# A fused DFT and two-layer MLP kernel: the order of its first loads, the way of one broadcast, and the place of one weight split

### Which function is being tuned?

```python
def reference(x, moe_w_in, moe_w_out, moe2_w_in, moe2_w_out, moe2_alpha):
    X = np.fft.fft(np.fft.fft(x, axis=1), axis=2).real   # x: (2, 3008, 256), f32
    x = X.reshape(6016, 256)
    h = x @ moe_w_in                                     # (256, 2048)
    x = (h * (1.0 / (1.0 + np.exp(-h)))) @ moe_w_out     # (2048, 256)
    h = x @ moe2_w_in                                    # (256, 2048)
    g = np.maximum(h, 0.0) + moe2_alpha * np.minimum(h, 0.0)
    return g @ moe2_w_out                                # (2048, 256)
```

### Which lines change?

- The first x tile and the small `x_half` are loaded ahead of everything else, and the other loads are reordered.
- The eight pieces of `ab` are made in the order of `A_JOBS`, the piece k in PSUM bank k; VectorE folds the first x tile before the first `ab` remainder, and the store of `a_line` waits for five remainders and not for eight.
- The first chunk's middle-feature row is no longer sent through memory: TensorE multiplies it by a row of ones into a PSUM bank (`spread_n0`), and ScalarE copies that to `n_all0`. The doubled a (`two_a`) and this come behind the transform of block 2.
- The first pair of the second output weights is split at the layers' boundary ahead of the first relu, and each other pair one step earlier.

```diff
@@ -36,6 +36,8 @@
 SLOTS = 4
+A_JOBS = [(1, 0), (1, 1), (1, 2), (0, 0), (1, 3), (0, 1), (0, 2), (0, 3)]
+N_ROW_JOBS = 5
 JOB_AFTER = {1: "n", 24: "t1p", 25: "t1q", 26: "t2", 27: "t3"}
@@ -84,7 +86,8 @@
         nfold2 = at("nfold2", XS_AT + 10432, [P, NT, 2], F32)
-        assert XS_AT + 10496 <= STAGE_AT
+        ones = at("ones", XS_AT + 10496, [P, P], F32R)
+        assert XS_AT + 11008 <= STAGE_AT
@@ -259,7 +262,7 @@
-        A2_BANK = 6
+        A2_BANK, N0_BANK = 7, 6
@@ -295,8 +298,8 @@
             STAGED_AT[32 + 2 * (i - WI2_ITEM)] = [i]
-        for i in range(WO2_ITEM, len(items)):
-            STAGED_AT[STEPS1 + i - WO2_ITEM] = [i]
+        for i in range(WO2_ITEM + 1, len(items)):
+            STAGED_AT[STEPS1 + i - WO2_ITEM - 1] = [i]
@@ -347,19 +350,19 @@
+            sp.dma_start(x_half_sb[:, :, :, :], x_half).then_inc(half_in, 16)
+            load_x(0)
             sp.dma_start(mt[:, :, :], feat_dft).then_inc(mt_in, 16)
             load_w(0)
-            sp.dma_start(x_half_sb[:, :, :, :], x_half).then_inc(half_in, 16)
             load_w(1)
-            load_x(0)
             load_w(2)
+            load_x(1)
             load_w(3)
             load_t1(0)
-            load_x(1)
+            load_x(2)
+            load_t1(1)
+            load_t1(2)
             sp.dma_start(alpha_sb[:, :], alpha_cols).then_inc(alpha_in, 16)
-            load_t1(1)
-            load_x(2)
-            load_t1(2)
             sp.dma_start(t2_sb[:, :, :], t2).then_inc(t2_in, 16)
@@ -406,16 +409,16 @@
-            def feature(fb):
-                if fb == 0:
+            def feature(k):
+                m, fb = A_JOBS[k]
+                if k == 0:
                     pe.wait_ge(mt_in, 16)
                 pe.wait_ge(w_in[fb], 16)
-                for m in range(2):
-                    for j in range(2):
-                        ins = pe.matmul(ps[:, 2 * fb + m, :], mt[:, j, m * P:(m + 1) * P],
-                                        w_sb[:, j, fb * 512:(fb + 1) * 512], start=j == 0, stop=j == 1)
-                    ins.then_inc(a_pe, 1)
+                for j in range(2):
+                    ins = pe.matmul(ps[:, k, :], mt[:, j, m * P:(m + 1) * P],
+                                    w_sb[:, j, fb * 512:(fb + 1) * 512], start=j == 0, stop=j == 1)
+                ins.then_inc(a_pe, 1)
@@ -426,6 +429,15 @@
                 ins.then_inc(a2_pe, 1)
+            def spread_n0():
+                pe.wait_ge(ones_done, 1)
+                pe.wait_ge(ab_lo, N0_BANK + 1)
+                pe.wait_ge(t1_lo, 2)
+                for i in range(2):
+                    ins = pe.matmul(ps[:, N0_BANK, 0:N], ones[0:1, :], pq[0:1, 0, 2 + i, :], start=i == 0, stop=i == 1)
+                ins.then_inc(n0_pe, 1)
@@ -550,8 +562,8 @@
-            for fb in range(4):
-                feature(fb)
+            for k in range(len(A_JOBS)):
+                feature(k)
             for q in range(QT):
@@ -561,15 +573,17 @@
                             transform1(0, s, blk, q)
-            two_a()
             pe.wait_ge(fold, FOLDS * QT)
-            pe.wait_ge(ab_lo, 8)
+            pe.wait_ge(ab_lo, 6)
             pe.wait_ge(t2_in, 16)
             for s in "pq":
                 transform23(2, 0, s)
+            two_a()
+            spread_n0()
             first1(0)
             first1(1)
             pe.wait_ge(a2_done, 1)
+            pe.wait_ge(n_done, 1)
             pe.wait_ge(t3_in, 16)
@@ -631,19 +645,20 @@
             act.activation(spare[:, 0:1], spare[:, 1:2], ACT.Silu)
-            for fb in range(4):
-                for m in range(2):
-                    act.wait_ge(a_pe, 2 * fb + m + 1)
-                    act.copy(ab[:, m, 0, fb * 512:(fb + 1) * 512], ps[:, 2 * fb + m, :]).then_inc(ab_hi, 1)
+            for k, (m, fb) in enumerate(A_JOBS):
+                act.wait_ge(a_pe, k + 1)
+                act.copy(ab[:, m, 0, fb * 512:(fb + 1) * 512], ps[:, k, :]).then_inc(ab_hi, 1)
             act.wait_ge(sign_done, 1)
             t1_copy(0, "p")
             t1_copy(0, "q")
             t1_round(0, "p")
             t1_round(0, "q")
+            t23_round(2, 0, "p")
+            t23_round(2, 0, "q")
             act.wait_ge(a2_pe, 1)
             act.copy(a2[:, :], ps[:, A2_BANK, 0:NF]).then_inc(a2_done, 1)
-            t23_round(2, 0, "p")
-            t23_round(2, 0, "q")
+            act.wait_ge(n0_pe, 1)
+            act.copy(n_all0[:, :], ps[:, N0_BANK, 0:N]).then_inc(n_done, 1)
             split_hi(0)
@@ -726,6 +741,7 @@
             silu(STEPS1 - 1)
+            split_hi(WO2_ITEM)
             for g in range(STEPS1, STEPS):
@@ -743,13 +759,13 @@
         def _(dve):
-            def ab_low(fb):
-                for m in range(2):
-                    dve.wait_ge(ab_hi, 2 * fb + m + 1)
-                    cols = slice(fb * 512, (fb + 1) * 512)
-                    dve.tensor_tensor(ab[:, m, 1, cols], ps[:, 2 * fb + m, :], ab[:, m, 0, cols].bitcast(F32),
-                                      ALU.subtract).then_inc(ab_lo, 1)
+            def ab_low(k):
+                m, fb = A_JOBS[k]
+                dve.wait_ge(ab_hi, k + 1)
+                cols = slice(fb * 512, (fb + 1) * 512)
+                dve.tensor_tensor(ab[:, m, 1, cols], ps[:, k, :], ab[:, m, 0, cols].bitcast(F32),
+                                  ALU.subtract).then_inc(ab_lo, 1)
@@ -872,14 +888,18 @@
             dve.memset(n_sign[0:1, :], 1.0).then_inc(sign_done, 1)
-            ab_low(0)
+            dve.memset(ones[0:1, :].bitcast(F32), 1.0).then_inc(ones_done, 1)
             fold_n()
             fold_x(0)
+            ab_low(0)
             ab_low(1)
             ab_low(2)
             fold_x(1)
-            ab_low(3)
+            for k in range(3, 6):
+                ab_low(k)
             fold_x(2)
+            ab_low(6)
+            ab_low(7)
             dve.wait_ge(alpha_in, 16)
@@ -952,7 +972,7 @@
-                pool.wait_ge(n_in if c else n0_in, 16 * max(c, 1))
+                pool.wait_ge(n_in, 16 * c)
                 if c >= 2:
@@ -963,22 +983,17 @@
             pool.dma_start(eye2[0:NF, :], two_eye).then_inc(eye_in, 16)
-            pool.wait_ge(ab_lo, 8)
+            pool.wait_ge(ab_lo, N_ROW_JOBS)
             pool.dma_start(a_line, ab[0:1, 1, :, :].bitcast(F32)).then_inc(a_out, 16)
             pool.wait_ge(a_out, 16)
             pool.dma_start(a_rows[0:NF, :, :].bitcast(F32),
                            a_line.rearrange("a i (f d) -> (a f) i d", d=P)).then_inc(a_in, 16)
-            pool.wait_ge(t1_lo, 2)
-            for i in range(2):
-                pool.dma_start(n_rows[0:1, i * N:(i + 1) * N], pq[0:1, 0, 2 + i, :].bitcast(F32)).then_inc(n0_out, 16)
-            pool.wait_ge(n0_out, 32)
-            pool.dma_start(n_parts[:, :, :].rearrange("p a t -> p (a t)"),
-                           n_rows[0:1, :].broadcast_to([P, 2 * N])).then_inc(n0_in, 16)
-            add_n(0)
             split_lo(0)
             for g in range(STEPS):
                 if g == STEPS1 - NF // 2:
                     split_xs_lo(0)
+                if g == STEPS1:
+                    split_lo(WO2_ITEM)
                 pool.wait_ge(gh_done, g + 1)
```

More of the change, by code:

```diff
@@ L169, in build @@
         t23_lo = sem("t23_lo")
-        n0_out = sem("n0_out")
-        n0_in = sem("n0_in")
+        ones_done = sem("ones_done")
+        n0_pe = sem("n0_pe")
         n_out = sem("n_out")
```

### Where does the old version spend its time?

The page is one execution under the profiler, slowest core; times in us unless marked ns, Lnnn a source line. Parts: engine busy times, 40 slices in busy tenths (PEclk is TensorE's granted clock), DMA queues, the critical chain, the costliest instruction groups (busy, mean ns, idle before and its releaser), DMA issues.

```text
span 983.0 us, 10723 instructions
## 1 busy us (share of the span) xinstructions
PE 961.4 (98%) x4190; PEld 784.3 (80%) x4190; DVE 431.1 (44%) x603; ACT 575.4 (59%) x680; POOL 497.3 (51%) x244
## 2 busy tenths in 40 slices
PE   7789999999999999999989999999999999999998
PEld 3467886788888888878878888888888888888887
DVE  5568994654544544553543232323323232232321
ACT  2266664676665666666655556565565656556554
POOL 0169553368756555565665444444444444444443
PEclk9999999999999999999999999999999999999999
DMA  9511100001100000000100000000000000000000
GB/s 357 203 43 40 46 1 1 16 28 54 33 1 22 1 0 1 1 1 1 43 13 8 22 1 22 1 22 21 1 22 1 22 1 22 22 1 21 1 22 22
DMA packets 12920, 28.46 MB, mean 29 GB/s; under 512 B 1366, under 2 KB 8580, under 8 KB 11844
## 3 DMA queue, kind: packets, MB, share of 16 engines
q1 hardware_dynamic: 12628, 27.21, 7.6%
q0 software_dynamic: 240, 0.55, 0.2%
HBM read 21.55 MB, written 6.21 MB: 28 GB/s over the span
## 4 chain that ended last, share of the span: by engine, by line
PE 89%; DVE 4%; POOL 2%; ACT 2%; issue 2%; DMA 1%; ACTq 0%; SPq 0%; DVEq 0%; POOLq 0%
PE ps L304 12%; PE ps L305 12%; PE ps L303 12%; PE ps L541 8%; PE ps L547 8%; PE ps L542 8%; PE ps L507 8%; PE ps L503 8%; PE ps L504 8%; PE ps L452 2%; POOL gl L985 1%; PE ps L436 1%; DVE g_sb L940 1%; PE ps L416 1%; DMA a_line<-ab 0%
## 5 line engine op out<-in xcount | busy, mean ns | idle before, releaser
L985 POOL TENSOR_TENSOR gl<-g_sb,gh 128x1004 fp32r<-128x1004 f32 x192 | 418.7, 2181 | 435.7 <-ACT gh L668 271.2
L940 DVE SCALAR_TENSOR_TENSOR g_sb<-h_sb,neg_alpha,g_sb 128x502 f32<-128x502 f32 x192 | 159.8, 873 | 353.0 <-ACT g_sb L663 353.0
L668 ACT CAST gh<-g_sb 128x1004 fp32r<-128x1004 f32 x96 | 99.0, 1032 | 136.0 <-DVE g_sb L940 136.0
L541 PE MATMUL ps<-gh,wo 128*128 128x502 f32 x384 | 148.8, 388 | 2.6 <-POOL wo L951 2.6
L503 PE MATMUL ps<-gh,wo 128*128 128x502 f32 x384 | 148.1, 386 | 0.6 <-DVE x L894 0.4
L504 PE MATMUL ps<-gh,wo 128*128 128x502 f32 x384 | 148.2, 386 | 0.0
L305 PE MATMUL ps<-xs,wi 128*128 128x502 f32 x384 | 148.0, 385 | 0.0
L303 PE MATMUL ps<-xs,wi 128*128 128x502 f32 x384 | 148.0, 385 | 0.0
L304 PE MATMUL ps<-xs,wi 128*128 128x502 f32 x384 | 148.0, 385 | 0.0
L542 PE MATMUL ps<-gh,wo 128*128 128x502 f32 x384 | 147.4, 384 | 0.0
L904 DVE SCALAR_TENSOR_TENSOR h_sb<-n_all,a,v_sb 128x502 f32<-128x502 f32 x96 | 81.9, 853 | 148.8 <-ACT v_sb L700 141.8
(11 more groups left out here) (77 smaller groups left out, 1136.0 us busy)
## 6 DMA issues: line engine op xcount, KB each, us to landing
x_tile<-x_tiles SPq DMA_DIRECT2D x6, 1024.0 KB, 13.2
out_t<-out_sb SPq DMA_DIRECT2D x11, 502.0 KB, 2.8
stage<-moe_w_out SPq DMA_DIRECT2D x16, 256.0 KB, 2.8
n_parts<-n_rows SPq DMA_DIRECT2D x5, 502.0 KB, 3.6
w_sb<-moe_w_in SPq DMA_DIRECT2D x4, 512.0 KB, 7.0
stage<-moe_w_in SPq DMA_DIRECT2D x8, 256.0 KB, 3.8
t_sb<-t SPq DMA_DIRECT2D x1, 1134.0 KB, 17.6
t_sb<-t SPq DMA_DIRECT2D x3, 376.0 KB, 11.1
```

What stands on the lines that cost most here:

```text
L541: pe.matmul(out[ft], wh, gh[g % 2][:, i, :], start=f == 0, stop=False)
L940: ins = dve.scalar_tensor_tensor(out=gs[:, i, :], in0=m[:, i, :], scalar=neg_alpha[:, f:f + 1], in1=gs[:, i, :], op0=ALU.mult, op1=ALU.add)
L985: pool.tensor_tensor(gl[g % 2][:, :, :], g_sb[g % 2][:, :, :], gh[g % 2][:, :, :].bitcast(F32), ALU.subtract).then_inc(gl_done, 1)
```

### How fast was the old version?

| | |
|---|---|
| time, median of 3 runs | 982.42 us (981.13 to 983.37) |
| profiled execution: time, span | 984.86 us, 983.0 us |
| mean granted TensorE clock | 0.997 |
| busy: TensorE, ScalarE, GpSimd, VectorE | 961.4, 575.4, 497.3, 431.1 us |
| DMA rate in the first of 40 slices | 357 GB/s |
| x tile load: size, median issue to landing | 1024 KB, 13.2 us |
| `a_line` store, then `a_rows` load: to landing | 4.8 us, 4.0 us |

### Did it help?

New time over old: 0.9906, so faster.

The changed kernel took 973.44 us (median of 4 runs, 973.11 to 973.94) against 982.89 us of the kernel before (981.13 to 984.01): ratio 0.9906, 95% interval 0.9889 to 0.9923, so 9.4 us less. Run again later beside the experiments it took 974.21 us against 982.28 us, ratio 0.9916 (0.9903 to 0.9930).

What follows compares the result with a forecast made beforehand. TensorE, back to back outside the start and the second layer's first steps, was taken to bound the kernel: 982.4 - 7.6 - 2.6 = 972.2 us, put at 972.8 us for small waits, range 970.3 to 976.0.

Steps and rivals of the forecast that it cites:

- The start: Up to the first layer's first full step: 10.95 us freed, 2.4 us and about 0.9 us lost, net 7.6 us.
- The second layer: TensorE's 2.6 us wait for GpSimd's late split of a wo2 pair goes, with the pairs one step earlier.
- The slow matmuls behind waits: In the start: 1.5 us at the transform's end and an estimated 0.8 us at job n would be freed.
- The first weights: In the start: 1 MB of x ahead delays the first matmul to about 8.0 from 5.61 us, 2.4 us lost.
- About 0.9 us for the spread: In the start: spreading the middle feature's row by two matmuls and a copy, with its wait, costs about 0.9 us.
- The strongest way to the other side: Features 5 us or more later, late ab subtractions, cast shifting second layer: about 985 us; slower by over 0.2%: chance 0.01.

### Why was the forecast right, and where two of its terms were off?

**The main cause.** TensorE sets the end of this kernel and is back to back in both versions from about 76 us on, save 1.0 us of short waits that both have and one wait in the second layer. The change took out TensorE's waits in the start (8.65 us in the first trace, against which it begins 3.5 us later) and that one (2.65 us), and 9.4 us went (982.89 to 973.44 us; 8.1 us, 982.28 to 974.21 us, when repeated). The first matmul of the first layer's second product came at 50.75 and 52.09 us in two traces of the changed kernel and at 59.41 and 55.71 us in two of the kernel before; the shift reached the end unchanged (first trace of each: 8.66 us there, 8.6 us at the second layer's first output matmul, and 11.7 us in the span with the second layer's wait). The forecast of 972.8 us had this mechanism, and its range of 970.3 to 976.0 us held the time. That it came within 1 us of 973.44 is in part luck: its larger term was probably too large, its smaller one too small.

**The start was taken as 7.6 us and was nearer 5 to 6 us.** With the early split of the second output weights undone the changed kernel took 977.49 us against 982.82 us: 5.3 us by the medians, 6.2 us by the ratio of 0.9937, whose interval (4.3 to 8.1 us) still holds 7.6. Traces agree with the smaller figure: that first matmul of the second product came at 59.41, 58.76 and 55.71 us in three traces with the start of before and at 50.75, 52.09, 51.54 and 51.66 us in four with the changed start, on average 6.4 us earlier. The forecast of the end point was right: it put the step behind job n (the twelve matmuls that waited for the first h) at 50.2 us, and it came at 49.11 and 50.45 us. The starting point wasn't: 57.76 us was read from one trace of a program whose start varies, an execution that took 984.86 us, 2 us over the median, and a second trace had 54.07 us there. The reading of each wait was sound; taking one execution's waits as the typical ones was the error, and the median that they were subtracted from wasn't that execution's time.

**The second layer was taken as 2.6 us and was 3 to 4 us.** The cause was read rightly: in the first trace GpSimd split xs from 489.71 us and the pair of weights only behind it, done at 494.15 us, and TensorE went on at 494.30 us; with each pair a step earlier that wait is in no trace. Its price was too small. The early split alone, in the kernel before, gave 3.8 us (979.01 against 982.83 us; the interval of its ratio reaches from 2.5 to 6.3 us). The bare wait, with TensorE kept busy ahead of it, cost 2.95 us (977.16 against 974.21 us). The row of the wait counts from the modelled end of a matmul, 0.39 us behind its start, where the next one could have started after 0.22 us; from start to start the hole is 3.03 us, 2.8 us more than usual. In three of five traces with this wait the clock fell behind it as well: with the spread alone the matmuls after the wait started 0.42 us apart and the granted clock was 0.57 from 488 to 492 us. The forecast had no such term here.

**The parts don't add up in the start, as the sum supposed.** With the early split in all four kernels, "spread" being the middle feature's row spread by TensorE and "order" the new order of loads and of VectorE's work (ratio to the kernel before in brackets):

| | row through memory | row spread by TensorE |
|---|---|---|
| order as before | 979.01 us (0.9955) | 977.85 us (0.9935) |
| new order | 979.58 us (0.9959) | 973.44 and 974.21 us (0.9906 and 0.9916) |

Alone the spread gives 1.2 us (2.0 by the ratios) and the order nothing; together they give 4.8 to 5.6 us (3.8 to 4.8). Without the split the ratios are 0.9979 for the spread, 0.9994 for the order and 0.9937 for both: 2.1, 0.6 and 6.2 us. One ratio is uncertain by about 2 us, so the size of the surplus is too; that there is one rests on both sets and on the traces, which show why.

Two paths lead to job n: TensorE's own work, and the row's way through memory from the end of the transform. With the row through memory, what TensorE wins or loses ahead of job n turns into a longer or shorter wait for h: in the second trace of before it lost 2.7 us in the transform of block 2, and its 4.6 us wait was gone. And the new order alone doesn't bring the transform's end forward: 35.2 us, against 36.5 and 33.9 us in two traces of before, since the weights land 3.4 us later, which is what the two fold waits (1.23 and 1.97 us) were worth. With the row spread, TensorE's own work is the only path, and then its holes and what follows them count in full: without the new order it waited up to 2.9 us for the doubled a, and the 12 matmuls behind took 5.68 instead of 3.95 us. The order itself has several parts (the loads, the order of the `ab` pieces, the earlier store of `a_line`, the place of `two_a`), and but for the place of x they weren't timed apart.

**The slow matmuls behind waits were taken as a fixed 2.3 us and vary.** The forecast took 1.5 us for the transform's end and estimated 0.8 us for job n. In that trace job n lost 1.5 us (5.43 against 3.96 us), and in the second trace of before neither was slow and the transform of block 2 lost 2.7 us instead. Of TensorE's two levels, 2.4 and 1.2 GHz, the kernel before showed the lower one behind a wait in both its traces, at another place in each (granted clock 0.68 from 30 to 35 us and 0.73 from 50 to 55 us in one; 0.62 from 35 to 40 us and 0.70 from 40 to 45 us in the other, and 1.00 again from 45 us on, behind work without a pause). Each of the six traces with new order and spread had 1.00 throughout its first 60 us. The Trainium skill, page "TensorE: Matmul & The Clock Gate", section "What's actually happening", says that idleness brings the array's clock to 1.2 GHz and that activity releases it; both directions agree with these rows.

What a fall costs is seen in executions of one kernel, by their mean granted clock. With the kernel before's waits filled with useless matmuls the four executions at 0.998 took 984.74 to 985.16 us and the eight above it 982.39 to 983.44 us. With the new order alone the time went from 980.32 us at 1.00 to 985.08 us at 0.995. The changed kernel had 1.00 in all eight executions, and they lie between 973.11 and 974.58 us. In the kernel before itself, 980.8 to 988.3 us, the mean clock doesn't order the times (984.86 us at 0.997, 982.46 us at 0.994), nor does it with split and spread added (975.81 us at 0.996, 979.31 us at 0.997); that falls make the wide spread of these two is argued from the traces and not shown.

**Two errors in the start cancelled, in one trace.** The first weights were forecast for 8.0 us, 2.4 us later than before for 1 MB at the mean DMA rate of 357 GB/s. That sum was wrong in itself, as 1 MB takes 2.9 us at this rate; they landed at 9.07 and 8.94 us. On the other side the features took 15.5 us in the first trace, where the 16.8 us of before was assumed, as TensorE spent 5 and not 8 matmuls at half pace. That was chance: in the second trace they took 16.9 us, and in the second trace of the kernel before 15.5 us. About 0.9 us for the spread was right: from the end of the doubled a to the first product's start it is 39.00 - 38.0 = 1.0 us.

**The strongest way to the other side didn't come.** x ahead of the weights delayed the features by 3.5 us, not by 5 or more, and ScalarE's extra cast brought no new wait of TensorE. But the place of x was a cost: with `feat_dft` and the first quarter of the weights loaded ahead of it the kernel took 971.61 us, 2.6 us less than the changed kernel beside it (974.21 us), as the features start at 6.8 us and the folds still end in time.

### What carries over to other kernels?

Where two paths lead to one instruction, a gain on one of them shows only once the other is shorter; time the parts alone and each left out before crediting one. Take a second trace before adding up waits from one, or at least set the profiled execution's time beside the median: here they were 2 us apart, a fifth of the gain. When executions of one kernel differ, sort them by their mean granted clock before calling the difference noise; in three of these kernels most of it went with that clock. Behind each idle stretch of TensorE look at the spacing of the next matmuls, since the row of the wait leaves that cost out.

### What did the runs show of the hardware?

- The same wait of 2.6 us was followed by a stretch at 1.2 GHz in three traces (the spread alone, the order alone, and the second trace of before) and by none in two (the first trace of before, and the whole change without the early split). Which it will be isn't to be read from the length of the wait. In the whole change without the early split a lower clock went with 0.9 us: 978.1 to 978.4 us in two executions at 0.998, 977.05 to 977.62 us in four at 1.00.
- The first matmuls of the kernel ran at half pace (0.86 us from start to start, later 0.43 us) while the granted clock of the profile read 1.00. In the kernel with the first weights loaded ahead of x, three useless f32 matmuls ahead of them brought the first four from 3.75 to 1.96 us; the time stayed (971.90 against 971.61 us), as the next weights landed when they did before. So at the very start the pace of the matmuls tells more than the granted clock.
- The two 2 KB stores of the row landed 2.3 us after their issue in the first trace of before and 1.5 us in the second. The Trainium skill, page "DMA: Bandwidth & Descriptors", section "Anatomy of one DMA — SWDGE (gpsimd) path", puts most of a transfer's fixed cost of about 2 us down to the receipt of its last byte; the two rows are near that size, and no run here shows where the time goes. Two trips through memory (these stores, and the load into all partitions, 4.0 us) and an addition were the 8.8 us from the first store's issue (41.11 us) to VectorE's use of the row (49.88 us) that two matmuls and a copy replaced.
